# Rows of the second half remade in another order, and pair 1 moved to other PSUM banks, in a three-stage attention and experts kernel

## The chip, the cores and the metric

One core of one Trainium2 chip runs the whole program. The metric is device time in microseconds (us): the median of the runs of one kernel.

## The reference, cut to what matters

```python
attn_out = _attn_ref(q, k, v, ...)            # 2 x 8 heads, 768 positions
x = attn_out.transpose(0, 2, 1, 3).reshape(B * S, H * D)      # 1536 rows x 512
x = _moe_ref(x, ...)                          # each row to one of 8 experts
# second expert stage, every row through all 4 experts:
p = domain_probs / (domain_probs.sum(-1, keepdims=True) + 1e-09)
for e in range(4):
    h = np.maximum(x @ w1[e], 0.0)            # 512 -> 1024
    out += p[:, e:e + 1] * (h @ w2[e])        # 1024 -> 512
```

All values are float32. The change touches only the second expert stage.

## The kernel before, in words

Every engine has its own program, written out by hand; semaphores order the engines against each other, and each engine takes its instructions strictly in the written order. Three stages follow one another: attention, the first experts, the second experts. Each float32 operand is held as two parts, a high one (a rounding to float32r, made by ScalarE, ACT) and a low one (the remainder, a subtraction, made by VectorE, DVE, or for weights by GpSimd, POOL). A product is then three matmuls: high by high, high by low, low by high.

The second stage works on two groups of 768 rows, one after the other. For each group it goes through 4 experts, and for each expert through 4 pairs of hidden blocks, so there are 32 pairs `q` (`QUADS`), 16 in a group. The rows of a group are cut in two halves of 384 columns (`HT`), and the first layer of a pair is done as seven products of half-size matrices (a Strassen-like scheme) in place of eight. These use sums and differences of the rows: `x_whole` (high and low part), `x_mixed`, `x_sums`, `x_rest`. The table `products` lists the seven, n = 0 to 6: n = 0 and 2 read `x_whole`, 1 and 6 `x_mixed`, 3 and 4 `x_sums`, 5 `x_rest`. Each is 6 matmuls of 384 columns. They go by turns into two PSUM banks, `TOP_X` and `TOP_Y` (6 and 7), so that n = 1, 3, 5 are in the second one.

Around the seven products of pair q, in each engine's order:

- TensorE (PE): `product(q, 0)` to `product(q, 6)` (line 1663), then `bottom(q - 1)` (line 1678), the second layer of the pair ahead, 36 matmuls of 512 columns in banks 0 to 5. Pair 1 follows pair 0 with nothing between, as `bottom(0)` comes after the products of pair 1. `product(q, 0)` waits until all five sums of the pair ahead have been read out (`added`).
- ACT: `first_product(q)` copies product 0 out of PSUM into `u2` (line 814); `first_block(q)` makes the first quarter of the hidden block `cs` from bank `TOP_X` (line 821), and waits for `hid_split` of the pair ahead because it overwrites `cs`; `summed_weights(q + 1)` (line 772); `hidden_high(q)` makes the high part of the whole hidden block `h2`, 1536 columns (line 829); `plain_weights(q + 2)` (line 767) and `second_weights(q + 2)` (line 782).
- DVE: `blocks_of(q)` is five sums of 384 columns (lines 1378, 1381, 1384, 1386, 1388), each adding a bank of PSUM to a block in SBUF; then `hidden_low(q)` makes the low part of the hidden block from two SBUF operands, 1536 columns (line 1393).
- POOL: `low_sums(q)` (line 586), `mix_weights(q + 1)` (lines 570, 573, 575), `low_plain(q + 1)` (line 580), `low_second(q + 1)` (line 593), all from SBUF to SBUF.

At q = 15 the rows of the second group have to replace those of the first. Since `x_whole` and the others are single buffers, a high part may be overwritten only when the last product of pair 15 that reads it is done. ACT then makes four high parts (lines 742, 752, 755, 742 again) and DVE four low parts (`rows_low`, line 1336). The products of pair 16 read them.

Of the kernel before, what the change touches and what calls it, by code (L numbers as in the profile page):

```python
# [7 lines left out]
F32 = mybir.dt.float32  # L8
# [3 lines left out]
ALU = mybir.AluOpType  # L12
ACT = mybir.ActivationFunctionType
# [35 lines left out]
BODIES = GROUPS * E2  # L49
QUADS = BODIES * KF // 2  # L50
RAWS = 4
TOP_X, TOP_Y = 6, 7
B11, B21, B22, T1, T3, T2, T4 = 0, 1, 3, 4, 5, 6, 7


def fused_kernel(nc, qkv, limits, emb, tau, probs, wts, consts, out):
# [4 lines left out]
    with ExitStack() as ctx:  # L61
# [3 lines left out]
        def sem(name):  # L65
            return ctx.enter_context(nc.semaphore(name))
# [229 lines left out]
        p1_ready = sem("p1_ready")  # L296
        c11_ready = sem("c11_ready")
        added = sem("added")
        hid_high = sem("hid_high")
        hid_split = sem("hid_split")  # L300
        hid_used = sem("hid_used")
# [43 lines left out]
        def bottom_done(eng, q):  # L345

            body, j = divmod(q, KF // 2)
            if j == KF // 2 - 1:
                eng.wait_ge(y2_ready, (body + 1) * (GT // P))
            else:  # L350
                eng.wait_ge(hid_used, body * (KF // 2 - 1) + j + 1)

        def h_bank(f):
            return (4, 5, 2)[f % 3]
# [273 lines left out]
        def _(act):  # L628
# [115 lines left out]
            def whole_high(g):  # L744
                rows_high(g, x_whole, 0, 0, KD)
# [63 lines left out]
            def first_product(q):  # L809

                act.wait_ge(top_done, 7 * q + 1)
                if q:
                    act.wait_ge(added, 5 * q)
                nc.scalar.copy(u2, ps[:, TOP_X, 0:HT]).then_inc(p1_ready, 1)  # L814

            def first_block(q):

                act.wait_ge(top_done, 7 * q + 3)
                if q:
                    act.wait_ge(hid_split, q)  # L820
                nc.scalar.activation(cs[:, 0:HT], ps[:, TOP_X, 0:HT], ACT.Relu).then_inc(c11_ready, 1)

            def hidden_high(q):

                act.wait_ge(added, 5 * q + 5)
                act.wait_ge(c11_ready, q + 1)
                if q >= 2:
                    bottom_done(act, q - 2)
                nc.scalar.activation(h2[:, q % 2, 0].rearrange("p f c -> p (f c)"), cs, ACT.Relu).then_inc(hid_high, 1)  # L829

            first_product(0)
            y_high_part(last)
            first_block(0)
            summed_weights(1)
            hidden_high(0)
            first_product(1)
            plain_weights(2)
            first_block(1)
            second_weights(2)
# [4 lines left out]
            for q in range(2, QUADS):  # L844
                first_product(q)
                first_block(q)
                if q + 1 < QUADS:
                    summed_weights(q + 1)
                if q == QUADS // GROUPS - 1:
                    act.wait_ge(top_done, 7 * (q + 1))  # L850
                    whole_high(1)
                    mixed_high(1)
                    sums_high(1)
                    rest_high(1)
                hidden_high(q)
                if q + 2 < QUADS:
                    plain_weights(q + 2)
                    second_weights(q + 2)
# [3 lines left out]
        def _(dve):  # L862
# [508 lines left out]
            hidden_part(prev, 0)  # L1371
            chunk(prev, final=True)

            def blocks_of(q):

                dve.wait_ge(p1_ready, q + 1)
                dve.wait_ge(top_done, 7 * q + 2)
                nc.vector.tensor_tensor(u2, u2, ps[:, TOP_Y, 0:HT], ALU.add).then_inc(added, 1)  # L1378
                dve.wait_ge(added, 5 * q + 1)
                dve.wait_ge(top_done, 7 * q + 4)  # L1380
                nc.vector.tensor_tensor(u3, u2, ps[:, TOP_Y, 0:HT], ALU.add).then_inc(added, 1)
                dve.wait_ge(added, 5 * q + 2)
                dve.wait_ge(top_done, 7 * q + 5)
                nc.vector.tensor_tensor(cs[:, 3 * HT:], u3, ps[:, TOP_X, 0:HT], ALU.add).then_inc(added, 1)
                dve.wait_ge(top_done, 7 * q + 6)
                nc.vector.tensor_tensor(cs[:, HT:2 * HT], u2, ps[:, TOP_Y, 0:HT], ALU.add).then_inc(added, 1)
                dve.wait_ge(top_done, 7 * q + 7)
                nc.vector.tensor_tensor(cs[:, 2 * HT:3 * HT], u2, ps[:, TOP_X, 0:HT], ALU.add).then_inc(added, 1)  # L1388

            def hidden_low(q):  # L1390

                dve.wait_ge(hid_high, q + 1)
                nc.vector.scalar_tensor_tensor(h2[:, q % 2, 1].rearrange("p f c -> p (f c)"), cs, 0.0,  # L1393
                                               h2[:, q % 2, 0].rearrange("p f c -> p (f c)").bitcast(F32),
                                               ALU.max, ALU.subtract).then_inc(hid_split, 1)

            def accumulate(body):

# [13 lines left out]
            for q in range(QUADS):  # L1412
                blocks_of(q)
                if q == QUADS // GROUPS - 1:
                    rows_low(1, 1, x_whole, half_rows(1, 0, 0, KD))
                    rows_low(1, 2, x_mixed, combined(1, 0, 0, KD))
                    rows_low(1, 3, x_sums, combined(1, 1, 0, KD))
                    rows_low(1, 4, x_rest, half_rows(1, 1, 2, 2))
                hidden_low(q)
                if q in (2, 3):  # L1420
                    combine(1, 2 * q - 4)
                    combine(1, 2 * q - 3)
                if q and q % (KF // 2) == 0:
                    accumulate(q // (KF // 2) - 1)
            accumulate(BODIES - 1)

# [2 lines left out]
        def _(pe):  # L1429
# [189 lines left out]
            def chunk(p, final=False, beside=None):  # L1619

                hidden(p, 1)
                for f in range(KF):
# [13 lines left out]
            products = ((x_whole, 0, B11, TOP_X, 1, (1, 1), True), (x_mixed, 0, T2, TOP_Y, 2, (3, 2), True),  # L1636
                        (x_whole, 2, B21, TOP_X, 1, (1, 1), False), (x_sums, 0, T3, TOP_Y, 2, (4, 3), True),
                        (x_sums, 2, T1, TOP_X, 2, (4, 3), True), (x_rest, 0, T4, TOP_Y, 2, (2, 4), False),
                        (x_mixed, 2, B22, TOP_X, 1, (3, 2), False))

            def product(q, n):

                rows, k0, op, bank, weights, rows_split, first = products[n]
# [138 lines left out]
```

## Time and profile before

| what | value |
|---|---|
| median of 3 runs | 834.13 us (832.9 to 834.87) |
| the profiled execution | 838.47 us, its span 836.6 us |
| PE busy | 812.1 us, 97% of the span |
| DVE busy | 435.8 us, 52% |
| POOL busy | 426.3 us, 51% |
| ACT busy | 374.6 us, 45% |
| mean granted TensorE clock | 0.99 |

The span is the time from the first to the last instruction on the core; the 1.87 us between it and the 838.47 us lie around the program. Busy times are sums over instructions of one engine. "PEclk" is the TensorE clock that was granted in a stretch, as a share of full speed.

### The profile page before, as it was taken

Reading aid. Unit: us, or ns where it says so; the run is one execution under the profiler, and the core shown is the slowest. Engines: PE = TensorE matmul, PEld = TensorE weight load, DVE = VectorE, ACT = ScalarE, POOL = GpSimd, SP = SyncE. Lnnn points to the kernel's source line nnn. Section 1 sums busy time; section 2 is a strip of 40 time slices with the busy share of each in tenths; the row PEclk is TensorE's granted clock in tenths of the full one; section 3 lists DMA queues with packets and bytes.
Section 4 is the critical chain, followed back from the end, with each engine's and each line's share of the span. In section 5 each row is a group of like instructions: output and inputs, shape, how many; then the busy total and the mean of one; then the engine's idle time right before and its main releaser. Section 6 shows DMA issues by size and latency. Waiting matters only on the chain.

```text
span 836.6 us, 14178 instructions
## 1 busy us (share of the span) xinstructions
PE 812.1 (97%) x5089; PEld 722.3 (86%) x5089; DVE 435.8 (52%) x948; ACT 374.6 (45%) x672; POOL 426.3 (51%) x249
## 2 busy tenths in 40 slices
PE   8999969999999999999999999998999999999996
PEld 5666648999999999888988889987998998998985
DVE  6887765777655576357334334347334334334332
ACT  4889882654555565342342342353234233333320
POOL 1460010011110149997677677676788677677612
PEclk9999988999999999999999999999999999999999
DMA  5667642663876622322212212211332321311001
GB/s 182 233 237 243 211 176 65 200 192 46 265 260 205 214 78 75 100 78 77 75 51 80 72 51 80 72 51 51 81 121 75 91 61 51 99 53 50 1 1 76
DMA packets 32651, 93.73 MB, mean 112 GB/s; under 512 B 7112, under 2 KB 7496, under 8 KB 32592
## 3 DMA queue, kind: packets, MB, share of 16 engines
q1 hardware_dynamic: 30192, 85.08, 32.3%
q0 software_dynamic: 2400, 7.87, 3.1%
q8 instruction: 37, 0.61, 0.3%
q14 instruction: 22, 0.18, 0.1%
HBM read 86.63 MB, written 6.30 MB: 111 GB/s over the span
## 4 chain that ended last, share of the span: by engine, by line
PE 92%; DVE 4%; issue 1%; ACT 1%; DMA 1%; POOL 0%; DVEq 0%; ACTq 0%; POOLq 0%
PE ps L1678 30%; PE ps L1663 28%; PE ps L1591 11%; PE ps L1605 11%; PE ps L1485 3%; PE ps L1497 3%; PE ps L1511 3%; PE ps L1525 1%; PE ps L1433 1%; PE ps L1580 1%; DVE h L1393 1%; DMA xg<-x_rows,idx_all 1%; DVE x_late L1336 1%; DVE x_early L1336 1%; ACT arena L638 0%
## 5 line engine op out<-in xcount | busy, mean ns | idle before, releaser
L1678 PE MATMUL ps<-ring,h 128*128 128x512 f32 x1152 | 267.4, 390 | 0.0
L1678 PEld LDWEIGHTS ps<-ring,h 128*128 128x128 f32 x1152 | 215.9, 188 | 43.8
L1663 PE MATMUL ps<-x_early,ring 128*128 128x384 f32 x896 | 178.6, 337 | 0.8 <-DVE blocks L1388 0.7
L1663 PEld LDWEIGHTS ps<-x_early,ring 128*128 128x128 f32 x896 | 157.9, 188 | 6.7 <-POOL ring L586 1.0
L586 POOL TENSOR_TENSOR ring<-tsum,ring 128x1024 fp32r<-128x1024 f32 x32 | 79.8, 2494 | 97.7 <-ACT ring L772 97.7
L580 POOL TENSOR_TENSOR ring<-raw,ring 128x1024 fp32r<-128x1024 f32 x32 | 106.6, 3330 | 20.6 <-ACT ring L767 20.6
L1591 PE MATMUL ps<-x1T,ring 128*128 (+1 forms) x768 | 102.7, 286 | 1.5 <-DVE x1T L1272 1.5
L1605 PE MATMUL ps<-hT,ring 128*128 128x256 f32 x768 | 102.3, 284 | 0.0
L1663 PE MATMUL ps<-x_late,ring 128*128 128x384 f32 x448 | 95.7, 341 | 4.5 <-DVE blocks L1378 4.5
L1591 PEld LDWEIGHTS ps<-x1T,ring 128*128 128x128 f32 x768 | 97.6, 195 | 1.7 <-issue 1.7
L1393 DVE SCALAR_TENSOR_TENSOR h<-blocks,h 128x1536 fp32r<-128x1536 f32 x32 | 71.8, 2244 | 48.3 <-ACT h L829 48.3
L1605 PEld LDWEIGHTS ps<-hT,ring 128*128 128x128 f32 x768 | 96.0, 192 | 0.0
L829 ACT ACTIVATE h<-blocks 128x1536 fp32r<-128x1536 f32 x32 | 47.7, 1491 | 106.9 <-DVE blocks L1388 106.9
L1378 DVE TENSOR_TENSOR blocks<-blocks,ps 128x384 f32<-128x384 f32 x32 | 17.7, 553 | 136.5 <-PE ps L1663 136.5
L814 ACT COPY blocks<-ps 128x384 f32<-128x384 f32 x32 | 15.4, 482 | 159.2 <-PE ps L1663 159.2
L1663 PEld LDWEIGHTS ps<-x_late,ring 128*128 128x128 f32 x448 | 78.8, 191 | 6.7 <-issue 5.1
L593 POOL TENSOR_TENSOR ring<-raw,ring 128x1024 fp32r<-128x1024 f32 x32 | 78.0, 2437 | 0.0
L1287 DVE TENSOR_TENSOR ring<-raw,ring 128x1024 fp32r<-128x1024 f32 x56 | 68.2, 1223 | 14.5 <-ACT ring L700 13.9
L557 POOL TENSOR_TENSOR scrap<-cst 128x1 f32 x6 | 1.9, 322 | 121.5 <-DVE idx_now L1282 121.5
L700 ACT CAST ring<-raw 128x1024 fp32r<-128x1024 f32 x56 | 58.4, 1045 | 4.7 <-DMA raw<-wts 3.5
L638 ACT ACTIVATE arena<-arena,nmax 128x256 f32<-128x256 f32 x96 | 48.0, 501 | 9.9 <-DVE nmax L1004 9.5
L570 POOL TENSOR_TENSOR tsum<-raw 128x512 f32<-128x512 f32 x32 | 43.5, 1361 | 7.2 <-issue 2.5
(186 smaller groups left out, 903.0 us busy)
## 6 DMA issues: line engine op xcount, KB each, us to landing
raw<-wts SPq DMA_DIRECT2D x128, 512.0 KB, 3.7
win<-qkv SPq DMA_DIRECT2D x32, 320.0 KB, 3.1
win<-qkv SPq DMA_DIRECT2D x8, 384.0 KB, 4.6
x_rows<-xrow SPq DMA_DIRECT2D x12, 256.0 KB, 3.0
xrow<-consts SPq DMA_DIRECT2D x1, 768.0 KB, 4.2
xg<-x_rows,idx_now POOLq DMA_INDIRECT x14, 5.1
result<-acc,tokd POOLq DMA_INDIRECT x12, 3.2
idx_all<-token_of SPq DMA_DIRECT2D x10, 0.5 KB
```

Of the source, the lines that this page charges most:

```text
L580: nc.gpsimd.tensor_tensor(mixed_weights(q, 1, 0), raw[:, 2 * q % RAWS, :], mixed_weights(q, 0, 0).bitcast(F32), ALU.subtract).then_inc(w1_ ...
L586: nc.gpsimd.tensor_tensor(mixed_weights(q, 1, 1), tsum, mixed_weights(q, 0, 1).bitcast(F32), ALU.subtract).then_inc(w1_split, 1)
L593: nc.gpsimd.tensor_tensor(quarter(j, 1), raw[:, (2 * q + 1) % RAWS, :], quarter(j, 0).bitcast(F32), ALU.subtract).then_inc(w2_split, 1)
L638: ins = nc.scalar.activation(pr, pr, ACT.Exp, bias=nmax[:, i % 2, hh:hh + 1], scale=-1.0, accum_out=sums[:, i, hh, 0:1])
L700: nc.scalar.copy(quarter(j, 0), raw[:, j, :]).then_inc(high_act, 1)
L829: nc.scalar.activation(h2[:, q % 2, 0].rearrange("p f c -> p (f c)"), cs, ACT.Relu).then_inc(hid_high, 1)
L1287: nc.vector.tensor_tensor(quarter(j, 1), raw[:, j, :], quarter(j, 0).bitcast(F32), ALU.subtract).then_inc(split_done, 1)
L1393: nc.vector.scalar_tensor_tensor(h2[:, q % 2, 1].rearrange("p f c -> p (f c)"), cs, 0.0, h2[:, q % 2, 0].rearrange("p f c -> p (f c)").bit ...
L1591: ins = nc.tensor.matmul(ps[:, h_bank(f), 0:CH], w1(wp, f, k), x1T[:, xp * KD + k, bass.ds(((p + 1) & 1) * CH, CH)], start=(k == 0 and n = ...
L1605: ins = nc.tensor.matmul(ps[:, d // 2, (d % 2) * CH:(d % 2) * CH + CH], w2(wp, f, d * P, P), hT[:, f % 4, hp_, :], start=(f == 0 and n == ...
L1663: ins = nc.tensor.matmul(ps[:, bank, 0:HT], mixed(q, wp, op, k), rows[xp][:, k0 + k, :], start=(first and k == 0 and m == 0), stop=(k == 1 ...
L1678: ins = nc.tensor.matmul(ps[:, t, :], h2[:, q % 2, hp_, i, t * P:t * P + P], w2(wp, 2 * j + i, 0, DM), start=(j == 0 and i == 0 and m == 0 ...
```

## The change

Three edits, all in the second expert stage.

1. Banks at the entrance. `top_bank` gives pair 1 the banks 4 and 5, and all other pairs 6 and 7 as before. The products 0 and 1 of pair 1 then no longer wait for the sums of pair 0. In return `bottom(0)` waits ahead of its fifth tile, which writes bank 4, until the sums of pair 1 have been read (`added` >= 10).
2. Pair 0's first block split off. The high and the low part of the first 384 columns of pair 0's hidden block are made on their own (`hidden_first_high`, `hidden_first_low`), so that `first_block(1)` waits for those alone; the other 1152 columns follow later. `blocks_of` is cut in three, `first_sum`, `middle_sums` and `last_sums`, with other work between them for pairs 0, 1 and 15.
3. The change of groups. At pair 15 the rows are remade in the order in which the last reads of them end: the whole rows, then the sums, the mixed ones and the rest. ACT makes the whole rows' high part right behind `first_block(15)`, DVE their low part between the sums 3 and 4, and `hidden_low(15)` goes ahead of the low part of the rest. The counts that the products wait for follow the new order.

```diff
-TOP_X, TOP_Y = 6, 7
+TOP_X, TOP_Y = 0, 1
...
+        def top_bank(q, which):
+
+            return 4 + which if q == 1 else 6 + which
...
             first_product(0)
             y_high_part(last)
             first_block(0)
+            hidden_first_high()
             summed_weights(1)
-            hidden_high(0)
             first_product(1)
+            hidden_high(0, HT)
             plain_weights(2)
             first_block(1)
...
                 first_product(q)
                 first_block(q)
+                if q == QUADS // GROUPS - 1:
+                    whole_high(1)
                 if q + 1 < QUADS:
                     summed_weights(q + 1)
                 if q == QUADS // GROUPS - 1:
-                    act.wait_ge(top_done, 7 * (q + 1))
-                    whole_high(1)
+                    act.wait_ge(top_done, 7 * q + 5)
+                    sums_high(1)
+                    act.wait_ge(top_done, 7 * q + 7)
                     mixed_high(1)
-                    sums_high(1)
                     rest_high(1)
                 hidden_high(q)
...
+            def low_rows(q, c0, cn, done):
+
+                r = "p f c -> p (f c)"
+                nc.vector.scalar_tensor_tensor(h2[:, q % 2, 1].rearrange(r)[:, c0:c0 + cn], cs[:, c0:c0 + cn], 0.0,
+                                               h2[:, q % 2, 0].rearrange(r)[:, c0:c0 + cn].bitcast(F32),
+                                               ALU.max, ALU.subtract).then_inc(done, 1)
...
+            first_sum(0)
+            middle_sums(0)
+            hidden_first_low()
+            last_sums(0)
+            first_sum(1)
+            hidden_low(0, HT)
+            middle_sums(1)
+            last_sums(1)
+            hidden_low(1)
+            for q in range(2, QUADS):
+                first_sum(q)
+                middle_sums(q)
                 if q == QUADS // GROUPS - 1:
                     rows_low(1, 1, x_whole, half_rows(1, 0, 0, KD))
-                    rows_low(1, 2, x_mixed, combined(1, 0, 0, KD))
-                    rows_low(1, 3, x_sums, combined(1, 1, 0, KD))
+                last_sums(q)
+                if q == QUADS // GROUPS - 1:
+                    rows_low(1, 2, x_sums, combined(1, 1, 0, KD))
+                    rows_low(1, 3, x_mixed, combined(1, 0, 0, KD))
+                hidden_low(q)
+                if q == QUADS // GROUPS - 1:
                     rows_low(1, 4, x_rest, half_rows(1, 1, 2, 2))
-                hidden_low(q)
...
-                if n == 0 and q:
+                if n == 0 and q > 1:
                     pe.wait_ge(added, 5 * q)
-                elif n == 1 and q:
+                elif n == 1 and q > 1:
                     pe.wait_ge(added, 5 * q - 1)
...
                 for t in range(GT // P):
+                    if q == 0 and t == 4:
+                        pe.wait_ge(added, 10)
```

The next two fences are DVE's order at the entrance, from the first sum of pair 0 on, before and then now. `blocks` holds `u2`, `u3` and `cs`, `h` is the hidden block `h2`, `ps` is PSUM.

```order
L1378 TENSOR_TENSOR blocks<-blocks,ps 128x384 [waits top_done,p1_ready]
L1381 TENSOR_TENSOR blocks<-blocks,ps 128x384 [waits top_done,added]
L1384 TENSOR_TENSOR blocks<-blocks,ps 128x384 [waits top_done,added]
L1386 TENSOR_TENSOR blocks<-blocks,ps 128x384 [waits top_done]
L1388 TENSOR_TENSOR blocks<-blocks,ps 128x384 [waits top_done]
L1393 SCALAR_TENSOR_TENSOR h<-blocks,h 128x1536 [waits hid_high]
L1378 TENSOR_TENSOR blocks<-blocks,ps 128x384 [waits top_done,p1_ready]
L1381 TENSOR_TENSOR blocks<-blocks,ps 128x384 [waits top_done,added]
```

```order
L1397 TENSOR_TENSOR blocks<-blocks,ps 128x384 [waits top_done,p1_ready]
L1403 TENSOR_TENSOR blocks<-blocks,ps 128x384 [waits top_done,added]
L1406 TENSOR_TENSOR blocks<-blocks,ps 128x384 [waits top_done,added]
L1418 SCALAR_TENSOR_TENSOR h<-blocks,h 128x384 [waits c11_high]
L1411 TENSOR_TENSOR blocks<-blocks,ps 128x384 [waits top_done]
L1413 TENSOR_TENSOR blocks<-blocks,ps 128x384 [waits top_done]
L1397 TENSOR_TENSOR blocks<-blocks,ps 128x384 [waits top_done,p1_ready]
L1418 SCALAR_TENSOR_TENSOR h<-blocks,h 128x1152 [waits hid_high]
L1403 TENSOR_TENSOR blocks<-blocks,ps 128x384 [waits top_done,added]
```

One instruction on two SBUF operands has become two: the one of 384 columns stands ahead of the last two sums of pair 0, the one of 1152 columns behind the first sum of pair 1.

The next two are DVE's order at pair 15, from its third sum to the first sum of pair 16, before and then now.

```order
L1384 TENSOR_TENSOR blocks<-blocks,ps 128x384 [waits top_done,added]
L1386 TENSOR_TENSOR blocks<-blocks,ps 128x384 [waits top_done]
L1388 TENSOR_TENSOR blocks<-blocks,ps 128x384 [waits top_done]
L1336 TENSOR_TENSOR x_early<-x,x_early 128x1536 [waits x2_high] x2
L1336 TENSOR_TENSOR x_late<-x,x_late 128x1536 [waits x2_high]
L1336 TENSOR_TENSOR x_late<-x,x_early 128x768 [waits x2_high]
L1393 SCALAR_TENSOR_TENSOR h<-blocks,h 128x1536 [waits hid_high]
L1378 TENSOR_TENSOR blocks<-blocks,ps 128x384 [waits top_done,p1_ready]
```

```order
L1406 TENSOR_TENSOR blocks<-blocks,ps 128x384 [waits top_done,added]
L1355 TENSOR_TENSOR x_early<-x,x_early 128x1536 [waits x2_high]
L1411 TENSOR_TENSOR blocks<-blocks,ps 128x384 [waits top_done]
L1413 TENSOR_TENSOR blocks<-blocks,ps 128x384 [waits top_done]
L1355 TENSOR_TENSOR x_late<-x,x_late 128x1536 [waits x2_high]
L1355 TENSOR_TENSOR x_early<-x,x_early 128x1536 [waits x2_high]
L1418 SCALAR_TENSOR_TENSOR h<-blocks,h 128x1536 [waits hid_high]
L1355 TENSOR_TENSOR x_late<-x,x_early 128x768 [waits x2_high]
L1397 TENSOR_TENSOR blocks<-blocks,ps 128x384 [waits top_done,p1_ready]
```

The same nine instructions stand there; the first remake has moved up by two sums, and the hidden block's low part by one place ahead of the last remake.

The last two are ACT's order at pair 15, from `first_block(15)` to `plain_weights(17)`, before and then now.

```order
L821 ACTIVATE blocks<-ps 128x384 [waits hid_split,top_done]
L772 CAST ring<-tsum 128x1024 [waits t_step]
L742 CAST x_early<-x 128x1536 [waits top_done]
L752 CAST x_early<-x 128x1536 [waits x2_sum]
L755 CAST x_late<-x 128x1536
L742 CAST x_early<-x 128x768
L829 ACTIVATE h<-blocks 128x1536 [waits hid_used,c11_ready,added]
L767 CAST ring<-raw 128x1024 [waits raw2_ready2,top_done]
```

```order
L829 ACTIVATE blocks<-ps 128x384 [waits hid_split,top_done]
L748 CAST x_early<-x 128x1536
L778 CAST ring<-tsum 128x1024 [waits t_step]
L761 CAST x_late<-x 128x1536 [waits top_done]
L758 CAST x_early<-x 128x1536 [waits x2_sum,top_done]
L748 CAST x_early<-x 128x768
L838 ACTIVATE h<-blocks 128x1536 [waits hid_used,c11_ready,added]
L773 CAST ring<-raw 128x1024 [waits raw2_ready2,top_done]
```

The high part of the whole rows now stands ahead of the weights' cast (line 772 before, 778 now), and the sums ahead of the mixed rows.

## Rows read from the trace of the kernel before

**Rows 1.** The page: the chain that ended last, by engine.

```profile
PE 92%; DVE 4%; issue 1%; ACT 1%; DMA 1%; POOL 0%; DVEq 0%; ACTq 0%; POOLq 0%
```

**Rows 2.** TensorE's waits, whole span: us in total, times, longest.

```profile
PE ps L1663 <- DVE blocks L1378: 4.5, 2, 3.7
PE ps L1663 <- DVE blocks L1388: 0.7, 1, 0.7
```

**Rows 3.** TensorE by stretch: length, busy (instructions), PEclk, DMA share, GB/s.

```profile
324.77:332.00 7.23, 6.49 (x39) 1.00 0.24 66
332.00:340.47 8.47, 7.69 (x42) 1.00 0.39 131
551.50:558.83 7.33, 7.33 (x44) 1.00 0.40 137
567.03:579.89 12.86, 9.15 (x44) 0.87 0.27 83
574.05:577.90 3.85, 3.85 (x14) 0.61 0.15 60
```

**Rows 4.** TensorE in order of time, change of groups: start, length, instruction.

```profile
567.03 3.31 PE L1663 MATMUL ps<-x_early,ring 128*128 128x384 f32 x18
574.05 3.49 PE L1663 MATMUL ps<-x_late,ring 128*128 128x384 f32 x12 [3.71 <-DVE blocks L1378]
```

**Rows 5.** DVE in order of time, change of groups.

```profile
553.88 0.55 DVE L1378 TENSOR_TENSOR blocks<-blocks,ps 128x384 f32<-128x384 f32 x1 [6.02 <-PE ps L1663]
...
557.01 0.55 DVE L1384 TENSOR_TENSOR blocks<-blocks,ps 128x384 f32<-128x384 f32 x1 [0.49 <-PE ps L1663]
...
560.54 4.31 DVE L1336 TENSOR_TENSOR x_early<-x,x_early 128x1536 fp32r<-128x1536 f32 x2 [0.96 <-ACT x_early L742]
...
566.45 3.17 DVE L1336 TENSOR_TENSOR x_late<-x,x_early 128x768 fp32r<-128x768 f32 x1
569.54 3.91 DVE L1393 SCALAR_TENSOR_TENSOR h<-blocks,h 128x1536 fp32r<-128x1536 f32 x1
573.37 0.54 DVE L1378 TENSOR_TENSOR blocks<-blocks,ps 128x384 f32<-128x384 f32 x1
```

**Rows 6.** POOL in order of time, change of groups.

```profile
556.36 2.40 POOL L586 TENSOR_TENSOR ring<-tsum,ring 128x1024 fp32r<-128x1024 f32 x1 [3.90 <-ACT ring L772]
558.90 1.30 POOL L570 TENSOR_TENSOR tsum<-raw 128x512 f32<-128x512 f32 x1
560.28 0.74 POOL L573 TENSOR_TENSOR tsum<-raw,tsum 128x256 f32<-128x256 f32 x1
561.10 2.14 POOL L575 TENSOR_TENSOR tsum<-raw,tsum 128x256 f32<-128x256 f32 x1
566.40 2.40 POOL L580 TENSOR_TENSOR ring<-raw,ring 128x1024 fp32r<-128x1024 f32 x1 [3.16 <-ACT ring L767]
568.76 3.07 POOL L593 TENSOR_TENSOR ring<-raw,ring 128x1024 fp32r<-128x1024 f32 x1
```

**Rows 7.** ACT in order of time, change of groups.

```profile
555.24 1.04 ACT L772 CAST ring<-tsum 128x1024 fp32r<-128x1024 f32 x1
559.03 1.48 ACT L742 CAST x_early<-x 128x1536 fp32r<-128x1536 f32 x1 [2.75 <-PE ps L1663]
...
565.29 1.04 ACT L767 CAST ring<-raw 128x1024 fp32r<-128x1024 f32 x1
```

**Rows 8.** TensorE in order of time, entrance.

```profile
332.00 3.38 PE L1663 MATMUL ps<-x_early,ring 128*128 128x384 f32 x18 [0.74 <-DVE blocks L1388]
336.16 2.33 PE L1663 MATMUL ps<-x_late,ring 128*128 128x384 f32 x12 [0.78 <-DVE blocks L1378]
```

**Rows 9.** DVE in order of time, entrance.

```profile
329.26 0.55 DVE L1384 TENSOR_TENSOR blocks<-blocks,ps 128x384 f32<-128x384 f32 x1 [0.50 <-PE ps L1663]
```

**Rows 10.** POOL in order of time, entrance.

```profile
329.20 2.38 POOL L586 TENSOR_TENSOR ring<-tsum,ring 128x1024 fp32r<-128x1024 f32 x1
```

**Rows 11.** ACT in order of time, entrance.

```profile
333.33 0.48 ACT L814 COPY blocks<-ps 128x384 f32<-128x384 f32 x1
```

More of the change, by code:

```diff
@@ L298, in fused_kernel @@
         added = sem("added")
+        c11_high = sem("c11_high")
+        c11_split = sem("c11_split")
         hid_high = sem("hid_high")
@@ L813, in first_product, with hidden_high, hidden_first_high @@
                     act.wait_ge(added, 5 * q)
-                nc.scalar.copy(u2, ps[:, TOP_X, 0:HT]).then_inc(p1_ready, 1)
+                nc.scalar.copy(u2, ps[:, top_bank(q, TOP_X), 0:HT]).then_inc(p1_ready, 1)
             def first_block(q):
                 act.wait_ge(top_done, 7 * q + 3)
-                if q:
+                if q == 1:
+                    act.wait_ge(c11_split, 1)
+                elif q:
                     act.wait_ge(hid_split, q)
-                nc.scalar.activation(cs[:, 0:HT], ps[:, TOP_X, 0:HT], ACT.Relu).then_inc(c11_ready, 1)
-            def hidden_high(q):
+                nc.scalar.activation(cs[:, 0:HT], ps[:, top_bank(q, TOP_X), 0:HT], ACT.Relu).then_inc(c11_ready, 1)
+            def hidden_high(q, first=0):
                 act.wait_ge(added, 5 * q + 5)
-                act.wait_ge(c11_ready, q + 1)
+                if not first:
+                    act.wait_ge(c11_ready, q + 1)
                 if q >= 2:
                     bottom_done(act, q - 2)
-                nc.scalar.activation(h2[:, q % 2, 0].rearrange("p f c -> p (f c)"), cs, ACT.Relu).then_inc(hid_high, 1)
+                nc.scalar.activation(h2[:, q % 2, 0].rearrange("p f c -> p (f c)")[:, first:], cs[:, first:],
+                                     ACT.Relu).then_inc(hid_high, 1)
+            def hidden_first_high():
+                act.wait_ge(c11_ready, 1)
+                nc.scalar.activation(h2[:, 0, 0].rearrange("p f c -> p (f c)")[:, 0:HT], cs[:, 0:HT],
+                                     ACT.Relu).then_inc(c11_high, 1)
             first_product(0)
@@ L1372, in _, with first_sum, middle_sums @@
             chunk(prev, final=True)
-            def blocks_of(q):
+            def first_sum(q):
                 dve.wait_ge(p1_ready, q + 1)
                 dve.wait_ge(top_done, 7 * q + 2)
-                nc.vector.tensor_tensor(u2, u2, ps[:, TOP_Y, 0:HT], ALU.add).then_inc(added, 1)
+                nc.vector.tensor_tensor(u2, u2, ps[:, top_bank(q, TOP_Y), 0:HT], ALU.add).then_inc(added, 1)
+            def middle_sums(q):
                 dve.wait_ge(added, 5 * q + 1)
                 dve.wait_ge(top_done, 7 * q + 4)
-                nc.vector.tensor_tensor(u3, u2, ps[:, TOP_Y, 0:HT], ALU.add).then_inc(added, 1)
+                nc.vector.tensor_tensor(u3, u2, ps[:, top_bank(q, TOP_Y), 0:HT], ALU.add).then_inc(added, 1)
@@ L1382, in blocks_of, with last_sums @@
                 dve.wait_ge(added, 5 * q + 2)
                 dve.wait_ge(top_done, 7 * q + 5)
-                nc.vector.tensor_tensor(cs[:, 3 * HT:], u3, ps[:, TOP_X, 0:HT], ALU.add).then_inc(added, 1)
+                nc.vector.tensor_tensor(cs[:, 3 * HT:], u3, ps[:, top_bank(q, TOP_X), 0:HT], ALU.add).then_inc(added, 1)
+            def last_sums(q):
                 dve.wait_ge(top_done, 7 * q + 6)
-                nc.vector.tensor_tensor(cs[:, HT:2 * HT], u2, ps[:, TOP_Y, 0:HT], ALU.add).then_inc(added, 1)
+                nc.vector.tensor_tensor(cs[:, HT:2 * HT], u2, ps[:, top_bank(q, TOP_Y), 0:HT], ALU.add).then_inc(added, 1)
@@ L1387, in blocks_of @@
                 dve.wait_ge(top_done, 7 * q + 7)
-                nc.vector.tensor_tensor(cs[:, 2 * HT:3 * HT], u2, ps[:, TOP_X, 0:HT], ALU.add).then_inc(added, 1)
-            def hidden_low(q):
+                nc.vector.tensor_tensor(cs[:, 2 * HT:3 * HT], u2, ps[:, top_bank(q, TOP_X), 0:HT], ALU.add).then_inc(added, 1)
+            def low_rows(q, c0, cn, done):
[3 more added lines that the diff above has]
+                                               ALU.max, ALU.subtract).then_inc(done, 1)
@@ L1392, in hidden_low, with hidden_first_low @@
+            def hidden_low(q, first=0):
                 dve.wait_ge(hid_high, q + 1)
-                nc.vector.scalar_tensor_tensor(h2[:, q % 2, 1].rearrange("p f c -> p (f c)"), cs, 0.0,
-                                               h2[:, q % 2, 0].rearrange("p f c -> p (f c)").bitcast(F32),
-                                               ALU.max, ALU.subtract).then_inc(hid_split, 1)
+                low_rows(q, first, 4 * HT - first, hid_split)
+            def hidden_first_low():
+                dve.wait_ge(c11_high, 1)
+                low_rows(0, 0, HT, c11_split)
@@ L1410, in accumulate @@
                     ins.then_inc(acc_done, 1)
-            for q in range(QUADS):
-                blocks_of(q)
+            first_sum(0)
[10 more added lines that the diff above has]
+                middle_sums(q)
                 if q == QUADS // GROUPS - 1:
                     rows_low(1, 1, x_whole, half_rows(1, 0, 0, KD))
-                    rows_low(1, 2, x_mixed, combined(1, 0, 0, KD))
-                    rows_low(1, 3, x_sums, combined(1, 1, 0, KD))
+                last_sums(q)
[4 more added lines that the diff above has]
+                if q == QUADS // GROUPS - 1:
                     rows_low(1, 4, x_rest, half_rows(1, 1, 2, 2))
-                hidden_low(q)
                 if q in (2, 3):
@@ L1422, in _ @@
                     combine(1, 2 * q - 3)
-                if q and q % (KF // 2) == 0:
+                if q % (KF // 2) == 0:
                     accumulate(q // (KF // 2) - 1)
@@ L1634, in chunk @@
                     project(p, f)
[L1636 to L1639, printed above, removed]
+            products = ((x_whole, 0, B11, TOP_X, 1, (1, 1), True), (x_mixed, 0, T2, TOP_Y, 2, (3, 3), True),
+                        (x_whole, 2, B21, TOP_X, 1, (1, 1), False), (x_sums, 0, T3, TOP_Y, 2, (4, 2), True),
+                        (x_sums, 2, T1, TOP_X, 2, (4, 2), True), (x_rest, 0, T4, TOP_Y, 2, (2, 4), False),
+                        (x_mixed, 2, B22, TOP_X, 1, (3, 3), False))
             def product(q, n):
-                rows, k0, op, bank, weights, rows_split, first = products[n]
+                rows, k0, op, which, weights, rows_split, first = products[n]
+                bank = top_bank(q, which)
                 g = q // (QUADS // GROUPS)
```

## Prediction, before the result was known

> **What bounds the kernel now.** I read the chain that ended last first: 92% of the span is TensorE [rows 1]. So only what makes TensorE wait, run slowly or do other work can move the time. The change adds and removes no matmul, so the question is its waits. In the second expert stage it has three of them, together 5.2 us [rows 2]: two for a sum of line 1378 (4.5 us, the longer one 3.7), one for line 1388 (0.7). That is a small prize, but a wait can cost more than its length, so I compared stretches [rows 3]. The seven products of a pair take 7.33 us when nothing disturbs them (one product is 1.05 us). At the change of groups they take 12.86 us: 5.53 us lost. Product 3 starts 3.87 us late (574.05, where 567.03 + 3.15 = 570.18 was due), the other 1.66 us are the clock: from 574.05 to 577.90 the granted clock is 0.61 against 1.00 around it, that is, most of this stretch ran at 1.2 GHz in place of 2.4 GHz, right behind the idle time [rows 3, 4]. At the entrance the six products of pair 0 from 324.77 on should take 6 x 1.05 = 6.28 us and take 7.23, and those of pair 1 take 8.47 in place of 7.33. That is 0.95 + 1.14 = 2.09 us, with the clock at 1.00. All there is to win is 5.53 + 2.09 = 7.6 us.
>
> **Why DVE is late at the change of groups.** Product 3 of pair 16 waits for the first sum, which should start at 569.41 (it starts 2.38 us after product 0: 553.88 - 551.50) [rows 3, 5]. In fact it starts at 573.37, behind four remakes and the hidden block's low part. Two of these are far too long [rows 5]: the remake of 768 columns takes 3.17 us, the low part 3.91. Beside them POOL stands [rows 6]: its line 580 runs 566.40 to 568.80, and DVE's remake, begun at 566.45, ends 0.82 after that; line 593 follows, and DVE's next ends 1.62 after its end at 571.83. The two engines do not overlap at all: a DVE instruction on two SBUF operands and a POOL instruction exclude each other, and at an end the one that was waiting gets its turn. POOL pays the same: line 575 takes 2.14 us in place of the 0.74 of its twin line 573, because a remake holds it up. Sums that read PSUM are not held up.
> The Trainium skill says the same (SBUF — State Buffer, Who interferes with whom): a VectorE instruction with two SBUF inputs contends with a GpSimd instruction that reads SBUF, and whoever starts first blocks the other for the whole instruction. The trace agrees (3.17 us for a remake that needs 0.82). By mere overlap the entrance below would give back its whole 2.09 us; by the lock it gives back half, which is the sum that I make, from the rows.
>
> **Cost of the remake's new order**, on the clock of the kernel before. ACT makes the whole rows' high part at 555.24 in place of the weights' cast, so it ends at 556.72; the cast ends at 557.66, 1.38 later than now [rows 7]. The sums follow until 559.04, the mixed until about 560.5, the rest 561.25, the hidden block 562.64, line 767 until 563.6. DVE's whole remake starts when the third sum ends, 557.5 [rows 5], and with 1.62 us ends at 559.1. From there I let the two engines alternate, with 1.62 us for each 1536 columns, 0.82 for 768, and for POOL about 2.3, 1.2, 0.6 and 0.6 us net for lines 586, 570, 573, 575 [rows 6]:
> POOL 586 to 561.4 (DVE does its last two PSUM sums beside it, until 560.1); DVE sums to 563.0; POOL 570 to 564.2; DVE mixed to 565.8; POOL 573 to 566.4; DVE hidden low to 568.0; POOL 575 to 568.7; DVE rest to 569.5; then POOL 580, ready since 563.7.
> What TensorE needs: product 1 the mixed rows by 568.08 (there at 565.8); product 5 the rest by 572.3 (569.5); `first_block(16)` the hidden low part by 570.4 (568.0); product 3 the first sum, which starts at about 569.5 and ends 570.0, and with 0.14 us from a DVE end to the matmul (573.91 to 574.05) frees product 3 at 570.14 to 570.2, against 570.18. So the wait is gone, but with nothing to spare, and without an idle time the clock does not fall. Gain 5.5 us; its lower bound, if one POOL instruction of 2.3 us still gets in between, is 5.5 - 2.3 = 3.2. POOL's line 586 is pushed back by 1.4 to 2.8 us; its result is wanted at 568.08 and there at 561.4. The same line for pair 17 is wanted at 583.6 and comes by about 576.5. Those delays are hidden.
>
> **Cost of the entrance.** Product 0 of pair 1 starts at 331.05 in place of 332.00 and needs no sum. But the new low part of 384 columns stands between DVE's sums 3 and 4. It is ready to start at 329.8, when sum 3 ends [rows 9], and POOL's line 586 holds the lock from 329.20 to 331.58 [rows 10]. DVE is shut out for 1.8 us, then does it in about 0.4 (a quarter of 1.62), until 332.0. Sums 4 and 5 end at 332.5 and 333.0, the latter 1.1 us later than before (331.86, by the 332.00 at which it released product 0, less the 0.14 us) [rows 8]. `first_product(1)` waits for it, copies for 0.48 [rows 11], ends at 333.5 and frees product 2 of pair 1 at 333.6, where 331.05 + 2.1 = 333.15 was wanted: a new wait of 0.5. On ACT there follow, ahead of `first_block(1)`, the high part of 1152 columns (1.16, between 0.48 for 384 and 1.48 for 1536) and line 767 (1.04) [rows 7, 11]: overlapping by some 0.1 each, they put the block's end at 335.9, and product 4 starts at 336.0 in place of 335.75, 0.3 more. On DVE the low part of 1152 columns waits for POOL's line 570 and keeps the next sum until 337.2: 0.25 more for product 5. Sum of new waits 0.5 + 0.3 + 0.25 = 1.05. `bottom(0)` starts at 338.38 + 1.05 = 339.4 in place of 340.47: gain 1.0 us. The bounds are 0 and 2.1. The wait that `bottom(0)` gets ahead of its fifth tile costs nothing: the sums of pair 1 end at about 340.3, the tile starts over 5 us behind 339.4. Everything in between, up to pair 15, is periodic and has no wait of TensorE, so the gain is carried to the end.
>
> **Sum.** 5.5 + 1.0 = 6.5 us. The profiled execution would go from 838.5 to 832.0 us (its span from 836.6 to 830.1). The median of 834.13 is 4.3 us (0.5%) under the profiled execution; I take the same difference off it: 827.6 us.
>
> **The rivals.**
> - Both edits do all they can, because the lock costs less at the entrance (the cast of line 772 comes late, so POOL starts behind DVE's short low part): 834.1 - 7.6 = 826.5. Against it: POOL's row at 329.20 shows no idle time ahead of it, so POOL's own work sets that start, not ACT [rows 10]. Chance 0.12.
> - The entrance gives nothing, the stalls just move from product 0 to products 2, 4 and 5: 834.1 - 5.5 = 828.6. For it: each of the three new waits is of the size of the old ones. 0.13.
> - The change of groups keeps a wait, since everything there ends within 0.1 us of its due time and ACT's earlier line 767 hands POOL more to alternate with: up to 2.3 us late, clock held: 834.1 - 3.2 - 1.0 = 829.9. Chance 0.18.
> - Slower than before: POOL is not alternated with but keeps the lock through its five waiting instructions (1.30 + 0.74 + 0.74 + 2.40 + 2.40 [rows 6] from 561.5 on, until 569.3). Then the mixed rows come at 572.5, the first sum ends near 575.9 less the rest, about 575.4, and product 3 starts at 575.5: 5.4 us late in place of 3.9, and the clock falls again for 1.66: 7.0 lost in place of 5.5, and 834.1 + 1.5 - 1.0 = 834.6, or 835.6 and more without the entrance. It decides from the point where DVE's first sum ends later than 573.9. Against it: at 568.80 DVE got its turn though line 593 was ready. 0.03.
> - Nothing happens, because the executions without the profiler do not have this stall (they are 4 us shorter): about 833. Against it: the stall is DVE's work in sequence, which no profiler adds. 0.04.
>
> My forecast (826.9 to 828.3) has 0.5. The range takes in all but the last two: from 826.5 to 829.9 by bounds, and half the spread of the three runs (1 us) downward, 0.5 upward: 825.5 to 830.4. A measurement of this kernel tells no less than about 0.2%, 1.7 us, from no change. Faster by more than that (under 832.5) 0.93, within 0.04, slower 0.03.
>
> **What the profile after would show.** TensorE's 3.7 us wait gone, the stretch of seven products of pair 16 near 7.33 us, granted clock 1.00 there; DVE's remakes alternating with POOL's instructions, the first sum of pair 16 about 2.4 us after its product 0. At the entrance DVE's low part of 384 columns with a length near 2.2 us, ending with POOL's line 586; the products of pair 1 taking 8.4 us from 331.05. I am wrong if DVE's first sum of pair 16 still starts over 1 us late, if the short low part takes under 1 us, or if a wait of TensorE stands in a place where there was none, above all in the products of pair 17.

## The result, and the profile after

| kernel | median of 6 runs | span of the profiled execution |
|---|---|---|
| before | 834.21 us (832.9 to 834.91) | 836.6 us |
| after | 831.08 us (830.39 to 831.41) | 828.6 us |

The ratio is 0.9961, with a 95% interval of 0.9951 to 0.9971: the change makes the kernel 3.1 us faster, at most 4.1. I had forecast 6.5 us, 827.6, in a range of 825.5 to 830.4. The sign is right, the size is twice too large and the time lies outside the range. Yet between the two profiled executions the span fell by 8.0 us, more than forecast. That contradiction is what the experiments have to settle. One of the 11 runs of e4 below took 1321.43 us at a mean granted clock of 0.557, where all others have about 0.99, and is left out of its ratio.

TensorE first: its waits in the changed kernel, whole span, those of the second expert stage (line 1712 now is line 1663 before) and the total share of the chain. The rows answer to [rows 1, 2].

```profile
PE 95%; DVE 2%; issue 1%; ACT 1%; DMA 0%; POOL 0%; DVEq 0%; ACTq 0%
```

```profile
PE ps L1712 <- ACT blocks L820: 0.3, 1, 0.3
```

The 5.2 us of listed waits are gone but for 0.3, a new one in pair 1. TensorE by stretch, with the columns of [rows 3]: the six products of pair 0, the seven of pair 1, the seven of pair 16.

```profile
322.69:328.97 6.28, 6.28 (x38) 1.00 0.13 21
328.97:337.44 8.47, 8.07 (x45) 1.00 0.49 172
563.86:571.23 7.37, 7.37 (x44) 1.00 0.21 62
```

Pair 16 takes 7.37 us, where it took 12.86 [rows 3], with the clock at 1.00. At the entrance pair 0 has no loss left (6.28, forecast 6.28) and pair 1 takes 8.47 (forecast 8.4), so 1.14 us over the undisturbed 7.33 remain. DVE and POOL in the changed kernel at the change of groups, in order of time; the rows answer to [rows 5, 6].

```profile
554.30 1.75 DVE L1355 TENSOR_TENSOR x_early<-x,x_early 128x1536 fp32r<-128x1536 f32 x1
...
556.90 3.05 DVE L1355 TENSOR_TENSOR x_late<-x,x_late 128x1536 fp32r<-128x1536 f32 x1
559.87 2.85 DVE L1355 TENSOR_TENSOR x_early<-x,x_early 128x1536 fp32r<-128x1536 f32 x1
562.64 2.29 DVE L1418 SCALAR_TENSOR_TENSOR h<-blocks,h 128x1536 fp32r<-128x1536 f32 x1
564.86 1.49 DVE L1355 TENSOR_TENSOR x_late<-x,x_early 128x768 fp32r<-128x768 f32 x1
566.27 0.54 DVE L1397 TENSOR_TENSOR blocks<-blocks,ps 128x384 f32<-128x384 f32 x1
```

```profile
554.52 3.80 POOL L592 TENSOR_TENSOR ring<-tsum,ring 128x1024 fp32r<-128x1024 f32 x1 [5.28 <-ACT ring L778]
558.47 2.64 POOL L576 TENSOR_TENSOR tsum<-raw 128x512 f32<-128x512 f32 x1
561.19 2.13 POOL L579 TENSOR_TENSOR tsum<-raw,tsum 128x256 f32<-128x256 f32 x1
563.39 2.13 POOL L581 TENSOR_TENSOR tsum<-raw,tsum 128x256 f32<-128x256 f32 x1
565.49 3.13 POOL L586 TENSOR_TENSOR ring<-raw,ring 128x1024 fp32r<-128x1024 f32 x1
```

The two engines take turns, instruction by instruction, as the sum had it. Counted from product 0 of pair 16 (563.86), the last remake ends 2.49 us later (forecast 2.5) and the first sum starts 2.41 later (forecast 2.4 to 2.5): on time, with nothing to spare. At the entrance, DVE's short low part:

```profile
327.63 2.32 DVE L1418 SCALAR_TENSOR_TENSOR h<-blocks,h 128x384 fp32r<-128x384 f32 x1
```

It lasts 2.32 us (forecast 2.2), nearly all of it shut out by POOL's line 592, which runs from 327.10 to 329.53. From product 0 of pair 0 to `bottom(0)` the kernel before takes 340.47 - 322.30 = 18.17 us and the changed one 337.44 - 320.21 = 17.23: 0.94 us gained, where 1.0 was forecast. So the 8.0 us of the two spans are 5.49 at the change of groups, 0.94 at the entrance, 2.09 ahead of the second stage (its first product starts at 320.21 in place of 322.30, in code that nothing touches) and half a microsecond in the other direction in the rest.

### The profile page after: what moved, and what is told of

Its sections match the earlier page's. It is cut to its first block, busy times and chain, and to the rows that moved or that the text cites. A ratio compares the mean times of both kernels' runs of the same rounds, so it can differ in the third digit from the quotient of the medians.

```text
span 828.6 us, 14180 instructions
## 1 busy us (share of the span) xinstructions
PE 809.3 (98%) x5089; PEld 719.7 (87%) x5089; DVE 437.3 (53%) x949; ACT 374.0 (45%) x673; POOL 430.1 (52%) x249
## 4 chain that ended last, share of the span: by engine, by line
PE 95%; DVE 2%; issue 1%; ACT 1%; DMA 0%; POOL 0%; DVEq 0%; ACTq 0%
PE ps L1729 32%; PE ps L1712 28%; PE ps L1639 11%; PE ps L1653 11%; PE ps L1533 3%; PE ps L1545 3%; PE ps L1559 3%; PE ps L1573 1%; PE ps L1481 1%; PE ps L1628 1%; ACT arena L644 0%; DVE h L1418 0%; DVE arena L1023 0%; DMA nraw<-limits 0%; DVE lanes L995 0%
## 5 line engine op out<-in xcount | busy, mean ns | idle before, releaser
L1418 DVE SCALAR_TENSOR_TENSOR h<-blocks,h 128x1536 fp32r<-128x1536 f32 (+2 forms) x33 | 74.4, 2256 | 47.2 <-ACT h L838 47.2
L838 ACT ACTIVATE h<-blocks 128x1536 fp32r<-128x1536 f32 (+1 forms) x32 | 47.4, 1481 | 100.8 <-DVE blocks L1413 100.8
```

The source lines that it names most:

```text
L1418: nc.vector.scalar_tensor_tensor(h2[:, q % 2, 1].rearrange(r)[:, c0:c0 + cn], cs[:, c0:c0 + cn], 0.0, h2[:, q % 2, 0].rearrange(r)[:, c0:c ...
```

## The experiments

The stretches meant below: "entrance" is from product 0 of pair 0 to the first matmul of `bottom(0)`, "pair 16" the seven products of pair 16 until `bottom(15)`, "first product" the start of the second stage. Runs e1 to e4 share their runs of the kernel before (median 833.76), e5 to e8 (833.68) and e9 to e12 (833.54) theirs.

**e1, the kernel before once more.** No edit.

> The kernel before, unchanged, for a second trace. The change took 8.0 us off the span of the profiled execution (836.6 to 828.6) but only 3.1 off the median (834.2 to 831.1). Theory A: the execution profiled first was an unusual one of its kernel, 4.3 us over its own median, because TensorE's clock was low in it for longer: about 2.1 us of that lie ahead of the second expert stage (its first product starts at 322.30 there and at 320.21 after the change) and 1.66 us at the change of groups. Then this trace has a span near 832.5, the first product near 320.2, the seven products of pair 16 in about 11.2 us in place of 12.86, with the wait of 3.7 us but little slow clock behind it. Theory B: the first trace is typical and the changed kernel loses something elsewhere; then this one shows 836 to 837 again, with 12.86 us and 322.3.

Measured: 833.74 us, ratio 0.9997 (0.9988 to 1.0005). First product 319.29, entrance 18.19, pair 16 in 9.11. TensorE (in order of time, then by stretch), DVE and POOL at the change of groups, to be laid beside [rows 3 to 6]:

```profile
564.19 3.31 PE L1663 MATMUL ps<-x_early,ring 128*128 128x384 f32 x18
569.00 2.35 PE L1663 MATMUL ps<-x_late,ring 128*128 128x384 f32 x12 [1.49 <-DVE blocks L1378]
```

```profile
564.19:573.30 9.11, 7.62 (x43) 1.00 0.36 109
569.00:573.30 4.30, 4.30 (x24) 1.00 0.50 165
```

```profile
563.57 0.94 DVE L1336 TENSOR_TENSOR x_late<-x,x_early 128x768 fp32r<-128x768 f32 x1
564.44 3.95 DVE L1393 SCALAR_TENSOR_TENSOR h<-blocks,h 128x1536 fp32r<-128x1536 f32 x1
568.31 0.54 DVE L1378 TENSOR_TENSOR blocks<-blocks,ps 128x384 f32<-128x384 f32 x1
```

```profile
563.56 3.20 POOL L580 TENSOR_TENSOR ring<-raw,ring 128x1024 fp32r<-128x1024 f32 x1 [3.20 <-ACT ring L767]
566.72 3.92 POOL L593 TENSOR_TENSOR ring<-raw,ring 128x1024 fp32r<-128x1024 f32 x1
```

Theory A is right that the first trace was unusual, and wrong on how: the wait itself is 1.49 us here, not 3.7, and the stretch 9.11 us, not the 11.2 expected. The clock behind the wait stays at 1.00. The same two instructions start within 0.01 us of each other, and this time DVE has the lock: it runs while POOL waits. Its remake takes 0.94 us in place of 3.17 [rows 5]; only its next instruction is shut out, by line 580. DVE loses one POOL instruction, not two.

**e2, the changed kernel once more.** No edit.

> The changed kernel, unchanged, timed on the chip of the other three. Both theories: ratio to the kernel before 0.996 (3.1 us). Theory A: the seven products of pair 16 again in 7.37 us, first product near 320.2, span 829 to 829.5. Theory B: some of its executions start the second stage later or have a stretch of low clock that the first trace does not show.

Measured: 831.18 us, ratio 0.9969 (0.9957 to 0.9981). First product 320.90, entrance 17.24, pair 16 in 7.38. The changed kernel hides no loss: theory B falls.

**e3, the remake's order alone.** The entrance edits are taken back:

```diff
-            return 4 + which if q == 1 else 6 + which
+            return 6 + which
...
-            hidden_first_high()
             summed_weights(1)
+            hidden_high(0)
             first_product(1)
-            hidden_high(0, HT)
```

> Only the third edit, the remake's order at the change of groups; the entrance as before. Theory A: it saves the wait of 3.9 us and no slow clock in a typical execution, less whatever makes up the difference to the 3.1 measured in all: ratio 0.9965 to 0.9975 (2 to 3 us). Theory B: it saves 5.5 us (0.9934) and the rest of the change costs 2.4.

Measured: 831.9 us, ratio 0.9979 (0.9970 to 0.9988), 1.8 us. Pair 16 in 7.36 us, entrance 18.17. The third edit is worth about 1.75 us, the 9.11 less the 7.36, and not 5.5. That is also a little less than the 2 to 3 us that theory A expected.

**e4, the entrance alone.** The third edit is taken back:

```diff
-                if q == QUADS // GROUPS - 1:
-                    whole_high(1)
                 if q + 1 < QUADS:
                     summed_weights(q + 1)
                 if q == QUADS // GROUPS - 1:
...
+                    act.wait_ge(top_done, 7 * (q + 1))
+                    whole_high(1)
...
```

> Only the first two edits, at the entrance; the change of groups as before. Theory A: 0.94 us, as the two traces have it from the first product of pair 0 to bottom(0) (18.17 to 17.23): ratio 0.9989. Theory B: it costs up to 2.4 us: ratio up to 1.003.

Measured: 832.5 us, ratio 0.9984 (0.9974 to 0.9994), 1.3 us. Entrance 17.22, pair 16 in 9.06 with the short wait of 1.48 us. The interval holds the 0.94 us of the trace. e3 and e4 together give 3.1 us; the whole change gave 3.1 us in the first series and 2.6 in e2.

**e5, POOL made to win the photo finish.** Four short fills, added to the kernel before, keep DVE back ahead of its last remake:

```diff
+                    for i in range(4):
+                        nc.vector.memset(pick[:, 3 * i:3 * i + 3, 0, :], 0.0)
                     rows_low(1, 4, x_rest, half_rows(1, 1, 2, 2))
```

> The kernel before with four tiny fills of VectorE (DVE) ahead of the last remake of 768 columns, so that it starts some 0.2 to 0.4 us later than GpSimd's (POOL's) line 580. In the first trace of the kernel before DVE starts that remake at 566.45, 0.05 us behind POOL, and is shut out for its 2.4 us; in the second both start at 563.56 and 563.57 and DVE gets the lock. Theory: this photo finish decides how late DVE is at pair 16. Then this kernel always takes the bad branch: the remake lasts about 3 us, the wait of TensorE is 3.7 to 4.0, the seven products of pair 16 take 11.2 (clock held) to 13.1 us (clock fallen) in place of 9.11, ratio 1.0025 to 1.0047. Rival: the order of the two has nothing to do with it, something else made the first trace slow there; then 9.1 to 9.4 us and a ratio of at most 1.0005.

Measured: 837.94 us (837.27 to 838.86), ratio 1.0056 (1.0042 to 1.0070). The first trace comes back, row by row: DVE's remake at 565.41, POOL's line 580 at 565.37.

```profile
565.37 2.40 POOL L580 TENSOR_TENSOR ring<-raw,ring 128x1024 fp32r<-128x1024 f32 x1 [3.22 <-ACT ring L767]
```

```profile
565.41 3.18 DVE L1336 TENSOR_TENSOR x_late<-x,x_early 128x768 fp32r<-128x768 f32 x1
...
568.51 3.91 DVE L1393 SCALAR_TENSOR_TENSOR h<-blocks,h 128x1536 fp32r<-128x1536 f32 x1
```

TensorE in e5, the seven products of pair 16 and the stretch behind their wait:

```profile
565.98:578.61 12.63, 8.89 (x43) 0.86 0.29 84
573.03:576.90 3.87, 3.87 (x15) 0.64 0.16 66
```

The wait is 3.73 us and the clock falls behind it, as in the first trace. The fills moved DVE by less than the 0.2 to 0.4 us meant, and 0.04 us were enough: which engine comes first makes the kernel 4.3 us slower. The rival is out. The 4.3 us are more than I expected (at most 3.9, ratio 1.0047): 3.5 are the stretch (12.63 less 9.11), and most of the rest is not in the second stage of this trace, which takes 514.6 us from its first product to the end (835.6 less 321.00), 3.7 more than in e1 (830.2 less 319.29).

**e6, DVE made to win.** One POOL instruction of the kernel before, on one column, ahead of line 580:

```diff
                 pool.wait_ge(w1_high, 2 * q + 1)
+                if q == QUADS // GROUPS + 1:
+                    nc.gpsimd.tensor_tensor(scrap[:, 0:1], cst[:, 0:1], cst[:, 0:1], ALU.subtract)
                 nc.gpsimd.tensor_tensor(mixed_weights(q, 1, 0), raw[:, 2 * q % RAWS, :],
...
```

> The kernel before with one tiny GpSimd (POOL) instruction (0.32 us) ahead of line 580 of pair 17, so that DVE's remake of 768 columns always starts first. Theory: the remake takes 0.9 us in every execution, the seven products of pair 16 about 9.1 to 9.2 us, the wait 1.5; as that is the usual branch already, ratio 0.9990 to 1.0000, and none of its times is above about 834.5. Rival: 12.8 us in some of the executions still, and times as high as the kernel before (836.0).

Measured: 832.53 us (830.62 to 833.06), ratio 0.9981 (0.9972 to 0.9991). My numbers were a miss: pair 16 takes 7.40 us, not 9.1, and the ratio lies under the 0.9990 to 1.0000 expected. None of the 11 times is above 833.06. TensorE's stretch, DVE and POOL:

```profile
566.23:573.63 7.40, 7.40 (x44) 1.00 0.23 71
```

```profile
565.60 0.94 DVE L1338 TENSOR_TENSOR x_late<-x,x_early 128x768 fp32r<-128x768 f32 x1
566.47 1.75 DVE L1395 SCALAR_TENSOR_TENSOR h<-blocks,h 128x1536 fp32r<-128x1536 f32 x1
568.61 0.55 DVE L1380 TENSOR_TENSOR blocks<-blocks,ps 128x384 f32<-128x384 f32 x1 [0.39 <-PE ps L1665]
```

```profile
565.61 0.99 POOL L581 TENSOR_TENSOR scrap<-cst 128x1 f32<-128x1 f32 x1 [3.22 <-ACT ring L769]
566.55 3.92 POOL L582 TENSOR_TENSOR ring<-raw,ring 128x1024 fp32r<-128x1024 f32 x1
```

The tiny instruction waits for the lock, and by the time it is through, DVE's next one has started 0.08 us ahead of POOL's long one. DVE wins twice and loses nothing. One instruction on POOL that computes nothing of use thus gives as much as the third edit, as far as the intervals tell (e3: 0.9979, 0.9970 to 0.9988).

**e7, the short low part later.** The changed kernel with

```diff
-            hidden_first_low()
             last_sums(0)
+            hidden_first_low()
             first_sum(1)
```

> The changed kernel with the low part of pair 0's first 384 columns moved behind the last two sums of pair 0. Theory of the lock: it no longer delays those sums, so the wait for the copy of product 0 of pair 1 (0.32 us) is gone; but POOL's line 599 has the lock by then (from 329.45), so the short low part ends only at about 332.3 and delays the first sum of pair 1: from product 0 of pair 0 to bottom(0) again about 17.2 us (changed kernel: 17.23), the wait only moved from product 2 to product 3. Rival, no lock: the short low part takes 0.5 us and the stretch is 16.1 to 16.4 us. Ratio to the kernel before 0.996 to 0.997 either way.

Measured: 831.08 us, ratio 0.9966 (0.9948 to 0.9984). Entrance 17.18; the wait has moved to product 3 of pair 1, and DVE is shut out by POOL's next instruction:

```profile
333.57 2.35 PE L1712 MATMUL ps<-x_late,ring 128*128 128x384 f32 x12 [0.60 <-DVE blocks L1397]
```

```profile
330.35 2.60 DVE L1418 SCALAR_TENSOR_TENSOR h<-blocks,h 128x384 fp32r<-128x384 f32 x1
```

The lock, not the place, sets the entrance.

**e8 and e12, the short low part on POOL.** The changed kernel with

```diff
             low_sums(1)
+            pool.wait_ge(c11_high, 1)
...
+            nc.gpsimd.tensor_tensor(h2[:, 0, 1]..., cs[:, 0:HT], h2[:, 0, 0]..., ALU.subtract).then_inc(c11_split, 1)
             low_second(1)
...
-            hidden_first_low()
             last_sums(0)
...
+                if q == 0:
+                    pe.wait_ge(c11_split, 1)
```

> The changed kernel with the low part of pair 0's first 384 columns made by GpSimd (POOL) itself, behind its line 592 of pair 1, and taken out of DVE's order. Theory of the lock: what holds the entrance back is DVE shut out by POOL twice; with the first of the two gone the sums of pair 0 end 1.1 us earlier, product 2 of pair 1 has no wait, and the stretch from product 0 of pair 0 to bottom(0) is about 16.6 us in place of 17.23: 0.5 to 0.6 us less than the changed kernel, ratio to the kernel before 0.9955 to 0.9970. If the lock is not the cause, 17.2 again or more, as POOL has 0.9 us more to do.

> The changed kernel with the first low part on POOL, timed once more as the candidate that beats both: from product 0 of pair 0 to bottom(0) 16.66 us, the seven products of pair 16 in 7.4, ratio to the kernel before 0.9960 to 0.9970.

Measured: 830.39 us both times, ratio 0.9966 (0.9952 to 0.9979) and 0.9962 (0.9949 to 0.9976). Entrance 16.66 and 16.63 us, 0.6 less than the changed kernel; POOL's instruction takes 1.04 us, and DVE's next one on two SBUF operands starts only 1.4 us after its end (332.43 in e8).

```profile
330.03 1.04 POOL L620 TENSOR_TENSOR h<-blocks,h 128x384 fp32r<-128x384 f32 x1
```

The medians are 0.7 to 0.8 us under those of the changed kernel (831.08 to 831.18), which fits, but the intervals overlap: shown in the stretch, not in the total time.

**e9, e10, e11, the kernel before, three more traces.** No edit.

> The kernel before, unchanged, one more trace, to see how often each branch of the photo finish comes up (two traces so far: 12.86 and 9.11 us for the seven products of pair 16). The times of the kernel before lie between 832.2 and 834.9, but for 836.0 and 837.9, which says that 9.1 is the usual branch: 9.1 expected, 12.6 to 12.9 in about one of ten.

> The same once more: 9.1 us expected for the seven products of pair 16; where DVE's remake starts 0.03 us or more behind POOL's line 580, 12.6 to 12.9.

> The same once more, with the start of the first product of the second stage to see how far it wanders without any change: 319 to 322.5 us expected.

The last column is the time of the execution that was traced.

| trace | DVE's remake starts after line 580 by | it takes | wait | pair 16 | first product | time |
|---|---|---|---|---|---|---|
| first | 0.05 us | 3.17 | 3.71 | 12.86 | 322.30 | 838.47 |
| e1 | 0.01 | 0.94 | 1.49 | 9.11 | 319.29 | 832.03 |
| e9 | 0.00 | 0.95 | 1.48 | 9.10 | 320.18 | 833.28 |
| e10 | -0.04 | 0.94 | 1.45 | 9.02 | 320.87 | 833.79 |
| e11 | 0.02 | 0.94 | 1.51 | 9.10 | 319.83 | 832.74 |
| e5 (DVE kept back) | 0.04 | 3.18 | 3.73 | 12.63 | 321.00 | 837.44 |

Up to 0.02 us behind line 580, DVE's remake still gets the lock; at 0.04 it does not. This is measured for these two instructions alone. In the changed kernel DVE's hidden low part meets POOL's line 576, and there 0.03 us by the recorded starts are enough to lose:

```profile
355.36 2.89 DVE L1418 SCALAR_TENSOR_TENSOR h<-blocks,h 128x1536 fp32r<-128x1536 f32 x1 [1.56 <-ACT h L838]
```

```profile
355.33 1.29 POOL L576 TENSOR_TENSOR tsum<-raw 128x512 f32<-128x512 f32 x1
```

POOL's instruction takes its own 1.29 us and DVE's its 1.62 and POOL's time on top. In e2, e4 and e7 the same pair starts 0.01 us apart and ends the same way (2.89, 2.90 and 2.90 us). The recorded starts thus do not tell the winner of a tie by themselves. In these four cases DVE comes out of an idle time of 1.56 us, while the remake at the change of groups follows another instruction directly; whether that is the reason is not shown.

Four of five traces of the kernel before show the short wait. The first product wanders by 3 us without any change. Theory A had put that on the clock, but the clock alone does not order the traces: from 80 to 160 us it is 0.94 in the first (first product at 322.30), 0.96 in e1 and e9 to e11, and 0.91 in e6 (321.32). This stays open.

## Why the prediction was wrong, point by point

- **What bounds the kernel:** right. TensorE does, and only its waits could be won.
- **The lock between DVE and POOL:** right, and the most exact part. Taking turns gave the ends at the change of groups to within about 0.1 us and the length of the short low part at the entrance (2.32, forecast 2.2), and e7 and e8 moved the entrance as the lock says. The Trainium skill's rule (SBUF — State Buffer, Who interferes with whom), that the two exclude each other for a whole instruction, holds in every trace here; that the first to start has the lock holds down to 0.04 us of the recorded starts, and below that not always (e1: DVE 0.01 us behind, and has it). With it comes what I did not draw from it: where two starts lie 0.05 us apart the winner can change from one execution to the next, and the rows that I read showed one outcome only.
- **Cost of the entrance:** right, 0.94 us against 1.0. Pair 1 loses 1.14 us (8.47 less 7.33) where 1.05 was forecast, and 0.5 of it ahead of product 2 as forecast (it starts at 331.59, where 328.97 + 2.1 = 331.07 was due).
- **Cost of the remake's new order:** this is the step that failed. "Gain 5.5 us" took the 12.86 us of one trace as what pair 16 takes in every execution. Where it stands after the change (7.37) was right; where it stands before was not: the usual execution takes 9.1 us, so the term is 1.75 us. The 3.75 us too much are 2.21 of a longer wait (product 3 starts 7.02 us after product 0, 4.81 in e1) and 1.54 behind it (5.84 us, 4.30 in e1). 5.5 should have been 1.75, and 1.75 + 0.94 = 2.7 against the 3.1 (2.4 to 4.1) measured. The slow clock of 1.66 us that I counted is no part of the usual execution either: behind the wait of 1.5 us the granted clock stays at 1.00.
- **From the profiled execution to the median:** the same step, seen from outside. I took "the same difference off it". The profiled execution (838.47) lay 3.6 us above the slowest of the three runs (834.87), and 4.3 above the median; 12.86 - 9.11 = 3.75 us of it were part of the very stall that I meant to win. That it lay outside was visible before, and I gave it 0.04, with the reason that the stall is DVE's own sequence. It is, but in two versions. The profiler does not add it: the profiled executions of e1 and e9 to e11 take 832.03 to 833.79 us and have the short version.
- **The rivals:** none described this. The nearest was the one in which the stall exists in the profiled execution only; the truth lay between it and the forecast, a stall a third as large. Of my sentences on POOL's turns, "at 568.80 DVE got its turn" held, and the slower rival did not come.
- **Open:** what makes the two starts move against each other by some hundredths of a microsecond between executions. Three of the 57 later times of the kernel before are high. One, 837.87, lies among the times of e5 (837.27 to 838.86) and may be the bad branch; 835.86 and 836.01 lie between. They have no trace here, so how often the long stall comes is not shown.

## What to carry to other kernels

Before the gain of a removed wait is counted, lay the profiled execution beside the range of the other runs: if it lies outside, the wait may be one that only this execution has, and a second trace of the same kernel is worth more than any further reading of the first. Where two engines share a lock, list who holds it when, and look for starts that fall within a few hundredths of a microsecond of each other: there a trace shows one of two kernels, the printed starts do not say for sure which engine wins, and a single tiny instruction (e6) can decide it. Where both need the lock, a short instruction put in a gap of one engine costs what the other engine holds at that moment, not its own length.

## What the runs showed of the hardware that was not expected

- A start 0.04 us behind the other engine's costs DVE 2.2 us on a remake of 0.94 us (3.18 in e5). DVE's next instruction is held up for 2.3 us in e5 and in e1 alike (3.91 and 3.95). The kernel takes 4.3 us more.
- Two ties end in opposite ways: against line 580 DVE has the lock from 0.01 and 0.02 us behind (e1, e11), against line 576 it loses from 0.01 to 0.03 us behind (changed kernel, e2, e4, e7).
- The granted clock fell to 0.61 and 0.64 of full speed, so mostly to 1.2 GHz, behind both waits of 3.7 us, and not at all behind the five of 1.5 us (e1, e4, e9 to e11: 1.00).
- A GpSimd instruction on one single column takes 0.99 us when a DVE instruction has the lock (e6).
